# Attention feeding two MLPs on one core: the first half step works between two buffers, weights are staged in eight places, and each step's level 0 stands in the unit before

**Profiler page.** One profiled execution on the slowest core, in us unless ns is written; L12 is line 12 of the kernel. 1 busy time (PEld: TensorE's weight loads), 2 busy tenths in 40 slices (PEclk: granted clock), 3 DMA queues, 4 the chain that ended last, 5 costly groups with the idle time before them and its releaser, 6 DMA issues.

```text
span 1046.7 us, 26406 instructions
## 1 busy us (share of the span) xinstructions
PE 971.3 (93%) x12096; PEld 813.0 (78%) x12096; DVE 608.5 (58%) x934; ACT 263.8 (25%) x493; POOL 51.2 (5%) x38
## 2 busy tenths in 40 slices
PE   3667888899899999999999999999999999999998
PEld 2666777778687778777787888888888888888886
DVE  4565487487457746864884589544445444454443
ACT  2222412322241323133222332221212212122111
POOL 1000000000000000000000277100000000000000
PEclk9876889999998999899999999999999999999999
DMA  9622402500520150042000332101001010000000
GB/s 239 162 66 72 137 3 64 153 33 19 144 85 3 54 161 32 3 124 91 33 3 3 137 105 91 61 1 61 1 1 61 1 61 1 1 31 0 31 1 31
DMA packets 18991, 61.62 MB, mean 59 GB/s; under 512 B 2560, under 2 KB 2688, under 8 KB 18880
## 3 DMA queue, kind: packets, MB, share of 16 engines
q1 hardware_dynamic: 18880, 59.94, 18.9%
HBM read 50.49 MB, written 9.44 MB: 57 GB/s over the span
## 4 chain that ended last, share of the span: by engine, by line
PE 84%; DVE 9%; issue 4%; ACT 1%; DMA 1%; SPq 0%; DVEq 0%; ACTq 0%
PE banks L809 37%; PE banks L824 35%; PE banks L697 7%; PE banks L769 2%; DVE A L523 2%; PE banks L710 1%; DMA masks<-in_masks_dram 1%; DVE W L508 1%; DVE S L556 1%; DVE S L558 1%; PE banks L723 1%; DVE K L493 1%; PE banks L742 1%; DVE wsp L591 1%; PE banks L748 1%
## 5 line engine op out<-in xcount | busy, mean ns | idle before, releaser
L809 PE MATMUL banks<-xh,wsp 128*128 128x512 f32 (+1 forms) x1248 | 408.3, 385 | 19.2 <-DVE wsp L591 16.9
L824 PE MATMUL banks<-gh,wsp 128*128 128x512 f32 (+1 forms) x1248 | 406.9, 384 | 1.1 <-issue 1.1
L809 PEld LDWEIGHTS banks<-xh,wsp 128*128 128x128 f32 x1248 | 236.5, 194 | 65.4 <-DVE wsp L591 18.7
L824 PEld LDWEIGHTS banks<-gh,wsp 128*128 128x128 f32 x1248 | 238.1, 195 | 44.3 <-issue 1.5
L824 PE MATMUL banks<-gl,wsp 128*128 128x512 f32 (+1 forms) x624 | 238.1, 382 | 2.3 <-issue 2.3
L809 PE MATMUL banks<-xl,wsp 128*128 128x512 f32 (+1 forms) x624 | 236.4, 379 | 0.0
L609 DVE SCALAR_TENSOR_TENSOR pos<-pos,banks 128x512 f32<-128x512 f32 x96 | 66.1, 688 | 175.2 <-ACT pos L428 175.2
L599 DVE SCALAR_TENSOR_TENSOR pos<-neg,minus_slopes,pos 128x512 f32<-128x512 f32 (+1 forms) x112 | 79.0, 705 | 123.6 <-ACT pos L423 123.6
L422 ACT ACTIVATE neg<-banks 128x512 f32<-128x512 f32 (+1 forms) x112 | 60.3, 538 | 339.7 <-PE banks L809 339.5
L824 PEld LDWEIGHTS banks<-gl,wsp 128*128 128x128 f32 x624 | 121.9, 195 | 23.3 <-issue 2.7
L428 ACT ACTIVATE pos<-banks,three 128x512 f32<-128x512 f32 x96 | 66.3, 691 | 283.9 <-PE banks L809 283.9
(11 more groups left out here) (42 smaller groups left out, 448.5 us busy)
## 6 DMA issues: line engine op xcount, KB each, us to landing
y2T<-in_w_dram SPq DMA_DIRECT2D x16, 384.0 KB, 3.3
stage<-in_w_dram SPq DMA_DIRECT2D x16, 384.0 KB, 3.0
KU<-in_k_dram SPq DMA_DIRECT2D x12, 448.0 KB, 4.9
A<-in_r_dram SPq DMA_DIRECT2D x12, 448.0 KB, 6.1
R<-in_r_dram SPq DMA_DIRECT2D x12, 448.0 KB, 3.9
K<-in_k_dram SPq DMA_DIRECT2D x12, 448.0 KB, 3.9
W<-in_w_dram SPq DMA_DIRECT2D x12, 448.0 KB, 5.6
V<-in_v_dram SPq DMA_DIRECT2D x12, 448.0 KB, 7.0
```

The costliest lines, as they stand in the source:

```text
L809: last = nc.tensor.matmul(psum[i % HR][:, 0:n], w_[a][:, k_ * 128:(k_ + 1) * 128], x_[b][:, k_, to:to + n], start=(k_ == 0 and j == 0), st ...
L824: last = nc.tensor.matmul(psum[YBANK + window][:, 0:n], w_[a][:, window * 128:(window + 1) * 128], g_[b], start=(f == 0 and j == 0), stop= ...
```

**Timings so far.**

| | us |
|---|---|
| median of 3 runs (1043.22 to 1046.51) | 1045.53 |
| the profiled execution, its own time | 1048.68 |
| its span | 1046.7 |
| TensorE busy in the span | 971.3 |
| VectorE busy | 608.5 |
| ScalarE busy | 263.8 |
| DMA queue of the data, share of 16 engines | 18.9% |

**Reference program.**

```python
for t in range(S):                                   # r, k, v, w: (4, 8, 768, 48)
    cur = einsum('bhd,bhe->bhde', u[None] * kt, vt)
    y[:, :, t] = einsum('bhd,bhde->bhe', rt, state + cur)
    state = wt[:, :, :, None] * state + einsum('bhd,bhe->bhde', kt, vt)
x = y.transpose(0, 2, 1, 3).reshape(3072, 384)
h = x @ w_in;  g = maximum(h, 0) + alpha * minimum(h, 0);  x = g @ w_out    # 384 -> 2048 -> 384
h = x @ w_in2; g = h * clip(h + 3, 0, 6) / 6;              out = g @ w_out2
```

**Modification.** Three things are changed together.

1. **Prologue.** K and R of step 0's group 0 are loaded once; VectorE writes the u half of KU and RU out of them, and ScalarE the plain half (`first_plain`). The levels go to and fro between K, R and two other buffers (`pos` and `neg`, which are not in use yet): VectorE writes the multiplied half into the other buffer, ScalarE copies the unmultiplied half (`keep`). `next_k` of level l waits for the scores of level l-1, not of level l. VectorE's order is now: level l+1's products, then level l's mask.
2. **Weights.** Eight places for tiles (over `y2T`, `gh` and the odd `xh`/`xl`, which are free until later); eight tiles are split before unit 0, and in unit 0 tile f+5 is split by VectorE and tile f+8 by ScalarE in iteration f.
3. **Slots.** Level 0 of step c stands in the unit ahead (slots 27 and 28, in unit 0 slots 24 and 26); level 1 moves from slot 3 to slot 0; `kv` of group 1, `y` and `s` move one slot later. KU and RU of the next step are multiplied by u earlier (iterations 9 or 10 to 12, where it was 13 and 14), RU by group.

```diff
-    AT_FIRST = (0, 3, 6, 9, 12, 15, 18, 20, 22, 24)
-    AT_STEP = (0, 1, 3, 5, 8, 10, 12, 14, 15, 16, 17, 18, 20, 22, 24)
+    AT_FIRST = (0, 4, 7, 10, 13, 17, 19, 19, 21, 23)
+    AT_SECOND = (-8, -6, 0, 5, 9, 12, 14, 16, 17, 18, 20, 21, 23, 25, 25)
+    AT_STEP = (-5, -4, 0, 5, 8, 10, 12, 14, 15, 16, 18, 19, 21, 23, 25)
+    SLOTS = {}
+    for x, at in zip(FIRST[1], AT_FIRST):
+        SLOTS.setdefault((0, at), []).append((0, x))
+    for c in range(1, NC):
+        for x, at in zip(STEP, AT_SECOND if c == 1 else AT_STEP):
+            SLOTS.setdefault((c, at) if at >= 0 else (c - 1, at + 2 * NT), []).append((c, x))
+    U_AT = {N: (9, 10, 12) if N == 0 else (10, 11, 12) for N in range(NC - 1)}
+    PLACES = (0, 1, 2, 3, 4, 5, 6, 7, 0, 1, 4, 5, 6, 7, 0, 1)
...
+        k_of = (K[0:PP, 0:TOK // 2], pos[:].rearrange("p j t -> p (j t)")[0:PP])
+        r_of = (R[0:PP, 0:TOK // 2], neg[:].rearrange("p j t -> p (j t)")[0:PP])
...
                 sp.dma_start(u_col[0:PP], u).then_inc(loaded_u, 16)
-                load_ku(0, 0)
-                load_ru(0, 0)
-                load_r(0, 0)
                 load_k(0, 0)
+                load_r(0, 0)
                 load_w(0, 0)
                 sp.dma_start(masks[:], masks_in).then_inc(loaded_masks, 16)
+                next_tile(0)
                 sp.dma_start(ident[0:PP], eye).then_inc(loaded_eye, 16)
-                next_tile(0)
                 load_v(0, 0)
                 next_tile(1)
+                next_tile(2)
                 sp.dma_start(slopes[:], alpha).then_inc(loaded_alpha, 16)
-                for load_it in (load_ku, load_ru, load_r, load_k, load_w, load_v):
+                for load_it in (load_ku, load_ru, load_k, load_r, load_w):
                     load_it(0, 1)
-                next_tile(2)
+                for f in range(3, 6):
+                    next_tile(f)
+                load_v(0, 1)
+                for f in range(6, 8):
+                    next_tile(f)
+                for f in range(8, 14):
+                    next_tile(f)
                 load_k(1, 0)
-                next_tile(3)
...
+                def keep(l):
+                    if l:
+                        act.wait_ge(k_up, leveled(0, l - 1, 0))
+                        act.wait_ge(k_kept, l)
+                    if l >= 2:
+                        act.wait_ge(scored, scored_at(0, l - 1, 0))
+                    nc.scalar.copy(halves(k_of[(l + 1) % 2], l)[1], halves(k_of[l % 2], l)[1]).then_inc(k_kept, 1)
+                    if l:
+                        act.wait_ge(r_up, leveled(0, l - 1, 0))
+                        act.wait_ge(r_kept, l)
+                    nc.scalar.copy(halves(r_of[(l + 1) % 2], l)[0], halves(r_of[l % 2], l)[0]).then_inc(r_kept, 1)
...
-                        dve.wait_ge(scored, scored_at(c, l, g))
+                        if not is_first(c, gs):
+                            dve.wait_ge(scored, scored_at(c, l, g))
+                        elif l >= 2:
+                            dve.wait_ge(scored, scored_at(c, l - 1, g))
+                        if is_first(c, gs):
+                            dve.wait_ge(k_kept, l)
...
+                next_level(0, 0, (0,))
                 dve.wait_ge(loaded_masks, 16)
-                for i, x in enumerate(FIRST[0]):
+                for x in PROLOGUE[:LV - 1]:
+                    next_level(0, x[1] + 1, (0,))
+                    mask(0, x)
+                split_lo(0)
+                split_lo(1)
+                for x in PROLOGUE[LV:]:
                     after(0, x)
-                    if i in (5, 6, 7):
-                        split_lo(i - 5)
+                    if x[0] == "kv":
+                        for f in (2, 3, 4):
+                            split_lo(f)
+                for f in (5, 6, 7):
+                    split_lo(f)
...
-                        if N == 0 and f + 3 < NT:
-                            split_lo(f + 3)
+                        if N == 0 and 8 <= f + 5 < NT:
+                            split_lo(f + 5)
```

More of the change, by code:

```diff
@@ L80, in attention_then_two_mlps @@
         xh_ready, xl_ready = sem("xh_ready"), sem("xl_ready")
-        staged = [sem("staged_even"), sem("staged_odd")]
+        staged = [sem(f"staged_{e}") for e in range(8)]
+        second_staged = [sem("second_staged_even"), sem("second_staged_odd")]
         hi_ready, w_ready = sem("hi_ready"), sem("w_ready")
@@ L93, in attention_then_two_mlps @@
         wsp = sbuf(whole, "wsp", [128, NT, 4, DM], f32r)
-        xh = sbuf(whole, "xh", [128, 2, KW, U], f32r)
-        xl = sbuf(whole, "xl", [128, 2, KW, U], f32r)
+        with ExitStack() as early:
+            stage1 = sbuf(early, "stage1", [128, 8, 2 * DM])
+        y2T = sbuf(whole, "y2T", [128, KW, U])
+        gh = sbuf(whole, "gh", [128, GR, U], f32r)
+        xh_odd, xl_odd, xh_even, xl_even = (sbuf(whole, n, [128, KW, U], f32r) for n in ("xh_odd", "xl_odd", "xh_even", "xl_even"))
+        gl = sbuf(whole, "gl", [128, GR, U], f32r)
+        xh, xl = (xh_even, xh_odd), (xl_even, xl_odd)
         pos = sbuf(whole, "pos", [128, PR, U])
         neg = sbuf(whole, "neg", [128, PR, U])
-        gh = sbuf(whole, "gh", [128, GR, U], f32r)
-        gl = sbuf(whole, "gl", [128, GR, U], f32r)
-        y2T = sbuf(whole, "y2T", [128, KW, U])
         slopes = sbuf(whole, "slopes", [128, NT])
@@ L143, in of_streams @@
             for g in gs:
-                engine.wait_ge(sems[g], 16 * (c + 1))
+                engine.wait_ge(sems[g], 16 * (c if g == 0 and sems in (loaded_ku, loaded_ru) else c + 1))
         def halves(x, l):
@@ L289, in _ @@
                 load_r(1, 0)
-                for f in range(4, NT):
+                for f in range(14, NT):
                     next_tile(f)
@@ L446, in split_x @@
                     act.wait_ge(loaded_x[n % 2], 16 * (n // 2 + 1))
-                    nc.scalar.copy(xh[:, n % 2], xin[:, n % 2]).then_inc(x2h_ready, 1)
+                    nc.scalar.copy(xh[n % 2][:], xin[:, n % 2]).then_inc(x2h_ready, 1)
                 act.wait_ge(loaded_u, 16)
                 act.wait_ge(zeros_ready, 1)
-                for i, x in enumerate(FIRST[0]):
+                first_plain()
+                for l in range(LV):
+                    keep(l)
+                    if l in (2, 4):
+                        split_hi(l // 2 - 1)
+                for x in PROLOGUE[LV:LV + 1] + PROLOGUE[LV - 1:LV] + PROLOGUE[LV + 1:]:
                     after(0, x)
-                    if i in (1, 2, 6):
-                        split_hi((1, 2, 6).index(i))
-                    if i == 4:
+                    if x[0] == "L":
+                        split_hi(2)
                         make_ku(0, (1,))
-                        make_ru(0, (1,))
-                split_hi(3)
+                        make_ru(0, 1)
+                    if x[0] == "kv":
+                        split_hi(3)
+                        split_hi(4)
+                for f in (5, 6, 7):
+                    split_hi(f)
                 activate(0)
@@ L497, in next_r @@
                     _, high = halves(columns(R, gs), l)
+                    to = high
+                    if is_first(c, gs):
+                        high, to = (halves(r_of[i % 2], l)[1] for i in (l, l + 1))
                     if l == 0:
@@ L686, in level_scores @@
                         pe.wait_ge(r_up, leveled(c, l - 1, g))
+                    k_l, r_l = K, R
+                    if l and is_first(c, gs):
+                        pe.wait_ge(k_kept, l)
+                        pe.wait_ge(r_kept, l)
+                        k_l, r_l = k_of[l % 2], r_of[l % 2]
                     at = pair_banks(c, x)
@@ L695, in level_scores @@
                             else:
-                                moving = halves(block(R, a, first + p, b), l)[1]
+                                moving = halves(block(r_l, a, first + p, b), l)[1]
                             last = nc.tensor.matmul(psum[at[a]][TB * b:TB * b + rows, p * width:(p + 1) * width],
-                                                    block(K if l else KU, a, first + p, b)[:, 0:rows], moving,
+                                                    block(k_l if l else KU, a, first + p, b)[:, 0:rows], moving,
                                                     start=True, stop=True)
@@ L830, in _ @@
                 pe.wait_ge(zeros_ready, 1)
-                for x in FIRST[0]:
+                for x in PROLOGUE:
                     visit(0, x)
```

118 lines of the change are left out of this document (68 added, 50 removed).

**After the run.** Faster: a run takes 4.6% less time than it did.

| | before | after |
|---|---|---|
| median (range) of 4 runs each, us | 1045.09 (1043.22 to 1046.51) | 995.95 (995.05 to 999.57) |
| ratio, 95% interval | | 0.9537, 0.9509 to 0.9566 |
| the profiled execution, its own time | 1048.68 | 999.57 |
| its span | 1046.7 | 997.6 |
| TensorE / VectorE / ScalarE busy | 971.3 / 608.5 / 263.8 | 951.9 / 605.8 / 272.5 |

The change is 4.6% faster. The forecast was 992.5 in 977 to 1013. The total is right within 3.5 us, but two of its terms, for units 0 and 1, were off in opposite directions.

What follows compares the result with a forecast made beforehand. TensorE's own order of work was taken as the bound wherever it isn't waiting or at half clock. Gains 4.1 + 21.7 + 10.2 + 17.0 = 53.0 off 1048.7 give 995.7 profiled, 992.5 median; range 977 to 1013.

Steps and rivals of the forecast that it cites:

- Prologue: Up to the first hidden block: four instruction packets at 6.4 us each hold the faster level chain; gain 4.1 us.
- Unit 0: Tile waits of 16.9 us go as tiles are split ahead; 64.0 us against 85.7, gain 21.7.
- waits by hand: Unit 0: new late points at level 4, kk and kv, KU's load, second level 0, unit 1's first result; 6.0 us.
- half clock: TensorE at reduced clock: unit 0 keeps 3 us at its start and 2 elsewhere; units 2 to 5 lose 7.9.
- Unit 1: Matmul work of 61.3 us plus waits and issue totals 68.3 us against 78.5; gain 10.2.
- issue 2.9: Unit 1: TensorE's waits for instructions, entered in the unit's sum as 2.9 us.
- packets are the bound: Rival, chance 0.20: at 8 us a packet the prologue loses 2.3, unit 0 waits 11.9; gain 34.6, time 1011 us.
- Units 2 to 5: Level 2 waits (6.0 us), half clock (7.9) and state waits (3.1) go; gain 17.0 us.
- The 3.2 us: Whole kernel: profiled execution's time lies 3.2 us above the median, taken off 995.7 to forecast 992.5.
- Everything hidden: Rival, chance 0.14: instruction packets arrive in time and the clock stays up; gain 66.2, time 979 us.
- Tiles stay late: Rival, chance 0.08: in unit 0 half of the 16.9 us of tile waits returns with its clock; 1004 us.
- Slower: Rival, chance 0.03: early level 0 makes VectorE wait for R of group 1, five times; 1051 us at 20 us loads.

Runs made afterwards that it cites:

- late loads: Changed kernel, with eleven loads behind tile 2 issued only when the prologue's last level's products are written: 995.85 us, ratio 0.9496; on repeat 994.98 us, ratio 0.9504.
- part 2 alone: Kernel before, with only the eight weight places and the new order of loads and splits; old slots and prologue: 1021.17 us, ratio 0.9751.
- part 3 alone: Kernel before, with only the new slots and earlier multiplications by u, for steps 2 to 5: 1034.03 us, ratio 0.9866.
- late loads and spread: Changed kernel, with tile loads held in the prologue, unit 1's last four visits in a slot each, and step 2's level 0 later: 999.01 us, ratio 0.9538.
- held loads: Changed kernel, with step 2's twelve loads waiting for s of group 1, KU and RU multiplied later, level 0 in unit 2: 997.26 us, one run.
- the change again: The changed kernel itself, unedited, measured a second time against the kernel before: 1000.18 us, ratio 0.9546.

**Why the prediction was right, and where not.**

**Prologue** (4.1 predicted, 3.6 measured): right, for its reason, and lucky in its mean. W's products begin at 9.45 (9.5 predicted), level 1 at 10.84 (11.6), and the last part of s at 37.59 (37.2): four packets in 26.8 us, 6.7 each where 6.4 was put. In detail they were not alike: packets started near 15, 24, 31.5 and 35 us, so one took 9 us behind a full queue (0.92 in the first 20 us), and another 3.5 while hardly any data moved (0.04 in 31.5 to 35 us), where the prediction had the queue full until about 35 us and 5.5 to 8 for each. The late loads show the cause. The issue waits of the changed prologue are 9.0 us (1.24 + 4.81 + 1.35 + 1.60). By the rule of the Trainium skill ("Runtime: NRT & Kernel Launch", Instruction fetch mechanics), that crossing a block is mostly hidden, most of them would not exist. The runs show it mostly hidden between the large matmuls and not hidden in two cases: under data loads, and where a block's worth of small matmuls runs faster than the next one comes.

**Unit 0** (21.7 predicted, 26.2 measured): the mechanism is right, as part 2 alone shows. The waits by hand, 6.0, were mis-sized: VectorE and ScalarE hold TensorE for 1.9 us in all, and the half clock, put at 5, came to 1.7 (55.1 busy x 0.03). The matmuls were put 3.3 us too low (50.1 + 1.7 against 55.1 busy), which takes a part of that back. And 59.5 was the shortest of six executions: the others took 60.1 to 62.0.

**Unit 1** (10.2 predicted, 0.7 measured): the term that failed, 9.5 us. Its parts: issue 6.7 where "issue 2.9" stood, 3.8; half clock 4.2 where none was put; VectorE 4.9 where 4.1 was put, 0.8; the remaining 0.7 in small gaps and in busy time (65.7 against 61.3 + 4.2). Two steps failed, then. One is the term "issue 2.9": it put a single wait of the size of unit 0's, though the change puts y and s of group 1 into one slot among narrow blocks. The rival that packets are the bound put 3 us more on unit 1, near the 3.8 that came, and 9.0 more on unit 0, where 2.4 in all came instead of 11.9. The other is the half clock, which was counted in units 0 and 2 to 5 only, though the earlier trace rows show 0.93 in unit 1 as well: TensorE was busy 65.7 us there before the change and after it, and the sum had 61.3. The price of a packet there isn't 8 us but 4.1 (from 161.77 to 165.87, with 126 matmuls of 1.75 us in between), with half clock behind. The 0.7 us themselves are a comparison of two executions; the kernel before's order took 81.5 us in unit 1 in the weights experiment.

**Units 2 to 5** (17.0 predicted, 18.6 measured): right, and part 3 alone shows it. Unit 3 gained 5.7 and units 2 and 5 6.4 and 4.0 (unit 3 of the kernel before ends at 401.3, unit 4 at 497.7). Unit 4, for which "as much" half clock was to go as in unit 3, gained only 2.6, with an issue wait in s and 0.69 of the clock in 425 to 430 us:

```profile
426.56 0.31 PE L859 MATMUL banks<-R,S 48*32 48x64 f32 x7 [1.37 <-issue]
```

The wait is there in every execution looked at (0.8 to 2.2 us in late loads and spread, held loads, and the change again, whose unit 4 took 91.9, 92.0 and 94.1), so it belongs to the program. Unit 4's gain itself is uncertain: over all executions with these slots it took 91.5 to 96.3 us, and in the weights experiment, with the old ones, 92.8. Unit 3, with its own slots as changed, took 90.0 in all but the held loads, where it took 90.2. Why a wait falls in unit 4 and not in unit 3 was not tried.

**The 3.2 us** between the profiled execution and the median came again as 3.6, by luck: the profiled execution was slower than all the others both times, and in the other kernels it lay between 2.0 us under the median and 2.4 above. The sum gave 995.7 for the profiled execution, whose time was 999.57. The 3.9 us between them are what is left of larger errors: 0.4 in the prologue, -4.5 in unit 0, 9.5 in unit 1 and -1.6 in units 2 to 5. So the total was met within 3.5 us partly because the terms for units 0 and 1 missed in opposite directions.

**The rivals.** *Everything hidden* is out: 9.0 us of issue waits in the prologue, 6.7 in unit 1. *Packets are the bound* is true of y and s in unit 1 and, for 2.4 us, of unit 0. *Tiles stay late* is out: no hidden block waits for L662. *Slower* is out: VectorE shows no wait for R in units 0 to 5; a wait for a load did appear in unit 1 (6.5 us, ScalarE for step 2's KU), but TensorE shows none for it.
